# Moving the second residual of w2 and the sums of the tokens from VectorE to GpSimd, and one small product ahead

## The diff under test

The subtraction that makes `w2l` in steps 1 to 23 and the four sums of token blocks for the second and third block of tokens move from VectorE to GpSimd. The sums come in steps 3 to 6 of a block in place of steps 1 and 2. The last residuals `bl` of a new block of tokens (products 5 and 6) are made at the end of the last step before it, in place of after the first `sum_c` of the new one. `up` of the last attention item goes ahead of `product(0, 6)`; it was behind `product(1, 0)`. The two semaphores for `w2l` become one, and the waits are renumbered to match.

```diff
@@ the queue of loads
             for n in range(2, NN):
                 sp.wait_ge(w1_lo, NQ * (n - 1))
                 load_w1(n)
-                if n == 2:
-                    sp.wait_ge(w2_first_lo, 2)
-                else:
-                    sp.wait_ge(w2_lo, 2 * (n - 2))
+                sp.wait_ge(w2_lo, 2 * (n - 1))
                 load_w2(n)
                 if n == 3:
                     sp.wait_ge(u_done, 2 * NI)
@@ GpSimd
+            def token_sum(t, s):
+                a, b = ((u_block(t, 0, 1), u_block(t, 0, 0)), (u_block(t, 1, 1), tsum(t)[:, 0, :, :]),
+                        (u_block(t, 1, 1), u_block(t, 0, 1)), (u_block(t, 1, 0), tsum(t)[:, 1, :, :]))[s]
+                if s == 0:
+                    pool.wait_ge(u_done, 2 * NI if t else 2 * PAIRS)
+                    if t:
+                        pool.wait_ge(b_lo, NQ * t)
+                if s == 1 or s == 3:
+                    pool.wait_ge(t_sum, 4 * t + (s + 1) // 2)
+                nc.gpsimd.tensor_tensor(tsum(t)[:, s, :, :], a, b, ALU.subtract).then_inc(t_sum, 1)
...
+            def rest_w2(n, h):
+                pool.wait_ge(w2_hi, 2 * n + h + 1)
+                nc.gpsimd.tensor_tensor(w2l[h][:, :], w2raw[n % 2][:, h, :], raw(w2h[h])[:, :],
+                                        ALU.subtract).then_inc(w2_lo, 1)
...
-            for t in range(NT - 1):
-                rstds(t)
+            for t in range(NT):
+                for j in range(NP):
+                    n = t * NP + j
+                    if n > 1:
+                        rest_w2(n - 1, 1)
+                    if n:
+                        rest_w2(n, 0)
+                    if t and j == 2:
+                        rstds(t - 1)
+                    if t < NT - 1 and 3 <= j <= 6:
+                        token_sum(t + 1, j - 3)
+            rest_w2(NN - 1, 1)
             rstds(NT - 1)
@@ VectorE
                     sum_c(n, 0)
-                    if t and j == 0:
-                        rest_b(t, range(5, NQ))
                     if n == 0:
                         xn_rest(NI - 1, 1)
-                    if n > 1:
-                        rest_w2(n - 1, 1)
                     weight_sums(n + 1, range(0, 3))
...
-                    else:
-                        rest_w2(n, 0)
                     rest_hid(n, 2)
...
                     if final:
-                        rest_b(t + 1, range(2, 5))
-                    elif t < NT - 1 and 1 <= j <= 2:
-                        token_sums(t + 1, range(2 * j - 2, 2 * j))
+                        rest_b(t + 1, range(2, NQ))
...
-            rest_w2(NN - 1, 1)
             add_x2(NT - 1, range(CT))
@@ TensorE
                 if c == 0:
                     pe.wait_ge(hid_lo, 3 * n + 2 + h)
-                    if n == 0:
-                        pe.wait_ge(w2_first_lo, h + 1)
-                    else:
-                        pe.wait_ge(w2_lo, 2 * n + h - 1)
+                    pe.wait_ge(w2_lo, 2 * n + h + 1)
...
             product(0, 5)
+            up(NI - 1)
             product(0, 6)
...
                     product(n, 0)
-                    if n == 1:
-                        up(NI - 1)
                     for q in range(1, 7):
```

More of the change, by code:

```diff
@@ L215, in retention_mlp_spatial_gating_kernel @@
         w2_lo = sem("w2_lo")
-        w2_first_lo = sem("w2_first_lo")
         pr_done = sem("pr_done")
@@ L456, in _ @@
                     first_weight_rest(range(4, NQ))
-                    first_rests_w2()
+                    rest_w2(0, 0)
+                    rest_w2(0, 1)
                 elif i == 5:
-                    first_token_sums()
+                    for q in range(4):
+                        token_sum(0, q)
                 elif i == 6:
@@ L672, in round_v @@
                     act.wait_ge(vn_done, CT * (NT - 1))
-                    act.wait_ge(w2_lo, 2 * NN - 2)
+                    act.wait_ge(w2_lo, 2 * NN)
                 if m == CT:
@@ L798, in rest_w1 @@
                                             ALU.subtract).then_inc(w1_lo, 1)
[L800 to L814, removed]
             def rest_b(t, qs):
```

## The program it belongs to

```python
# attention: B=2, H=8, S=768, D=64
state = gamma * state + einsum('bhd,bhe->bhde', k[:, :, t], v[:, :, t])
y[:, :, t] = scale * einsum('bhd,bhde->bhe', q[:, :, t], state)
x = y.transpose(0, 2, 1, 3).reshape(B, S, 512)
# mixer: token mixing of rank 32, then an MLP 512 -> 2048 -> 512
h = x.transpose(0, 2, 1) @ U @ V
u = x + h.transpose(0, 2, 1)
x = u + maximum(u @ w_ch1, 0) @ w_ch2
# gated MLP: 512 -> 1024, half of it normalised and mixed over the 768 tokens
h = maximum(x @ w_in, 0)
u, v = h[..., :512], h[..., 512:]
v_n = (v - mean(v)) / sqrt(var(v) + 1e-6)
v_s = einsum('ts,bsd->btd', w_spatial, v_n) + b_spatial[None, :, None]
out = (u * v_s) @ w_out
```

## The kernel as it stood

| what | value |
|---|---|
| time, median of 3 (lowest to highest) | 478.41 us (477.96 to 478.69) |
| profiled execution | 478.69 us, span 476.8 us |
| TensorE (PE) busy | 467.6 us, 98% |
| VectorE (DVE) busy | 318.0 us, 67% |
| ScalarE (ACT) busy | 233.2 us, 49% |
| GpSimd (POOL) busy | 53.7 us, 11% |
| granted TensorE clock | 1.00 |
| PE waits for DVE, all of `hl` L838 and `c` L830 | 0.7 us and 0.8 us, one wait each |
| PE waits for ACT `p` L549 | 1.4 us in two waits, the longer 0.8 us |
| DVE, 46 subtractions `w2l` (L802) | 31.4 us, 684 ns each |
| PE idle, 130 to 400 us of the span | 0 us |

### Its profile

How to read it: one execution, slowest core, us unless ns; L and a number is a source line. 1 busy time by engine, 2 the same in 40 slices (tenths; PEclk the granted TensorE clock), 3 DMA queues, 4 the chain that set the end, 5 groups by cost and what they waited for, 6 DMA issues and landing times.

```text
span 476.8 us, 8542 instructions
## 1 busy us (share of the span) xinstructions
PE 467.6 (98%) x3176; PEld 418.0 (88%) x3176; DVE 318.0 (67%) x697; ACT 233.2 (49%) x540; POOL 53.7 (11%) x56
## 2 busy tenths in 40 slices
PE   8999998999999999999999999999999999999997
PEld 5788897988999988888999988888998889999997
DVE  4788978878889977653779965743755684611630
ACT  1666745556667554533557644544543732222112
POOL 2278960000000000100000000100000050000000
PEclk9999999999999999999999999999999999999999
DMA  8989801362222322201222412210215200011003
GB/s 278 405 296 307 290 3 45 135 219 89 88 90 90 99 78 90 88 21 69 89 89 89 135 42 89 90 54 37 88 45 229 91 0 1 1 68 66 1 0 133
DMA packets 19929, 50.31 MB, mean 106 GB/s; under 512 B 1456, under 2 KB 3120, under 8 KB 18608
## 3 DMA queue, kind: packets, MB, share of 16 engines
q1 hardware_dynamic: 19472, 49.24, 30.0%
q10 hardware_dynamic: 416, 0.53, 0.4%
HBM read 46.61 MB, written 3.15 MB: 104 GB/s over the span
## 4 chain that ended last, share of the span: by engine, by line
PE 92%; DMA 4%; DVE 2%; ACT 1%; issue 1%; DVEq 0%; ACTq 0%
PE bank L1265 10%; PE bank L1177 9%; PE bank L1175 9%; PE bank L1178 9%; PE bank L1156 8%; PE bank L1158 8%; PE bank L1159 8%; PE bank L1280 7%; PE bank L1025 3%; PE bank L1217 2%; PE bank L1216 2%; PE bank L1215 2%; DMA w1raw<-w 2%; PE bank L1070 2%; PE bank L1064 2%; DMA tab<-decay 2%
## 5 line engine op out<-in xcount | busy, mean ns | idle before, releaser
L1156 PE MATMUL bank<-bh,w1c 128*128 128x256 f32 x336 | 94.8, 282 | 3.0 <-ACT p L549 1.4
L1159 PE MATMUL bank<-bh,w1c 128*128 128x256 f32 x336 | 94.7, 282 | 0.0
L1158 PE MATMUL bank<-bl,w1c 128*128 128x256 f32 x336 | 94.6, 282 | 0.0
L1177 PE MATMUL bank<-hl,w2h 128*128 128x512 f32 x192 | 75.9, 396 | 0.0
L1175 PE MATMUL bank<-hh,w2h 128*128 128x512 f32 x192 | 75.8, 395 | 0.0
L1178 PE MATMUL bank<-hh,w2l 128*128 128x512 f32 x192 | 74.7, 389 | 0.0
L1156 PEld LDWEIGHTS bank<-bh,w1c 128*128 128x128 f32 x336 | 63.5, 189 | 10.3 <-DVE w1c L797 2.8
L830 DVE TENSOR_TENSOR c<-bank,p 128x256 f32<-128x256 f32 x72 | 30.5, 424 | 60.0 <-PE bank L1159 45.3
L1158 PEld LDWEIGHTS bank<-bl,w1c 128*128 128x128 f32 x336 | 63.4, 189 | 5.5
L1159 PEld LDWEIGHTS bank<-bh,w1c 128*128 128x128 f32 x336 | 63.4, 189 | 0.0
L549 ACT ACTIVATE p<-bank 128x256 f32<-128x256 f32 x72 | 27.5, 382 | 43.6 <-PE bank L1159 42.3
(11 more groups left out here) (120 smaller groups left out, 906.4 us busy)
## 6 DMA issues: line engine op xcount, KB each, us to landing
w1raw<-w SPq DMA_DIRECT2D x24, 512.0 KB, 5.1
w2raw<-w SPq DMA_DIRECT2D x24, 512.0 KB, 4.0
att<-attn SPq DMA_DIRECT2D x7, 1152.0 KB, 7.4
att<-attn SPq DMA_DIRECT2D x10, 384.0 KB, 5.5
out_T<-stage SPq DMA_DIRECT2D x7, 384.0 KB, 2.3
wsp_raw<-w_sp SPq DMA_DIRECT2D x1, 2304.0 KB, 8.2
winraw<-w_in SPq DMA_DIRECT2D x1, 2048.0 KB, 10.7
tab<-decay SPq DMA_DIRECT2D x7, 258.0 KB, 4.4
```

The lines of the kernel that those rows point to most:

```text
L1156: mm(o, w1c[k][:, 0, q, s], bh[:, q, c, :], start=(opens and c == 0), stop=False, skip_group_check=True)
L1158: mm(o, w1c[k][:, 0, q, s], bl[:, q, c, :], start=False, stop=False, skip_group_check=True)
L1159: m = mm(o, w1c[k][:, 1, q, s], bh[:, q, c, :], start=False, stop=(c == 1), skip_group_check=True)
L1177: mm(ch_ps[c][:, :], w2h[h][:, s], hl[k][:, h, :], start=False, stop=False, skip_group_check=True)
```

## Forecast, written ahead of the run

The prediction took TensorE, busy 467.6 of 476.8 us, to bound the kernel. It summed 478.4 + 0.6 (late load) + 0.0 - 0.0 = 479.0 us, range 478.2 to 480.2.

## Measured

Change in run time: +0.59%.

The changed kernel takes 481.59 us against 478.41 us (median; ratio 1.0059, 95% interval 1.0041 to 1.0078). By the medians it is slower by 3.2 us, outside the predicted range. One of the five timed executions behind 481.59 us took 2615.54 us and is counted in that median; the ratio is of the fast runs alone and comes to 2.8 us (2.0 to 3.7).

The account below looks back on a forecast made before the run.

Parts of the forecast that it names:

- VectorE gets some 34 us of relief, but TensorE does not wait for it, so the gain is nothing.: Whole kernel: the change takes some 34 us off VectorE, for which TensorE does not wait, so it gains nothing.
- GpSimd's subtraction still comes in time.: In a plain step, `w2l` on GpSimd takes 1.57 us, not 0.68, with some 1.2 us of slack before TensorE.
- The strongest way to slower is that GpSimd's subtraction gets longer beside VectorE, or that the bunched residuals hold up the first sum at the borders: 482 us.: GpSimd misses 1.2 us slack in many steps, or `sum_c` waits at borders: about 482 us; slower by over 0.2%: chance 0.30.
- The moved `up` comes back as a longer wait.: Step 0: `up` fills the 0.8 us wait for `c`; about 0.5 us comes back waiting for `hl`, net 0.0.
- The late load slides with the issue: +0.6 us.: Loads `w2raw`, `winraw`, `w1raw` are issued 0.4 to 1.0 us later; TensorE's wait until 103.10 slides too, adding 0.6 us.

## Looking back

### Why the prediction was wrong

The main cause: a VectorE instruction that reads two tensors in SBUF and a GpSimd instruction that reads its own there block each other. At the two borders, where a new block of tokens begins (steps 8 and 16 of the 24), this blocked time added to two instructions that the change had put ahead of an urgent sum. TensorE stood still for 1.62 and 1.53 us there, and the two steps grew by 3.6 us together.

The step that failed is the first one below: the prediction took the durations of VectorE's remaining instructions as given, and its sum held no cost for the borders. By the traces the differences are +3.62 us at the borders, -1.02 us in step 3 where +0.6 us was put, +0.16 us in step 7, and -0.24 us from the start of the last step to the end, +2.5 us in all.

- **"VectorE gets some 34 us of relief, but TensorE does not wait for it, so the gain is nothing."** Right that there was no gain, wrong in both halves of the reason. VectorE lost 54 instructions, 36.9 us by their old durations, and its busy time only went from 318.0 to 316.9 us, since others got longer: the weight sums `wsum` from `w1raw` 418 to 767 ns on the mean, the residuals `winl` 683 to 1513 ns, the residuals `bl` from `u` 684 to 1048 ns. And TensorE did wait for it, at the borders. I took the durations of the instructions that stay as given, and looked only at how long the moved one would take on its new engine. The trace of the kernel before could have warned me: four `vn` beside a GpSimd subtraction took 1.51 us each in it, the eight others 0.54 us.
- **"GpSimd's subtraction still comes in time."** Right. It takes 1.40 us on the mean, and the profile shows no wait of TensorE for `w2l`. Nearly all steps have the same length to 0.02 us in both kernels.
- **"The strongest way to slower is that GpSimd's subtraction gets longer beside VectorE, or that the bunched residuals hold up the first sum at the borders: 482 us."** This was the side on which it ended, at 481.59 us, but as two ways apart. GpSimd's own length made no wait for `w2l`. The bunching mattered only with the blocking. With the new order of the residuals alone, in the kernel before, the border steps grew by 0.15 us together (478.54 us). With the GpSimd work as changed but the old order they grew by 1.0 us (478.44 us, level with the kernel before because step 3 was 0.78 us shorter). With both, the first sum of a block came 3.0 us later within its step, against a slack of 1.33 us, and they grew by 1.86 and 1.76 us. That the 482 us come so near is in part luck, since they count no gain in step 3.
- **"The moved `up` comes back as a longer wait."** Right. The wait for `c` in step 0 fell from 0.85 to 0.49 us, and the next one, for `hl` in step 1, rose from 0.71 to 1.07 us. Steps 0 and 1 take 19.91 us before and 19.90 us after.
- **"The late load slides with the issue: +0.6 us."** The slide was right (the issue came 0.48 us later, within the 0.4 to 1.0 us), the consequence had the wrong sign. The load of `w1raw` was ready 1.0 us earlier within the schedule, and step 3 took 10.56 us, not 11.58. With all subtractions on VectorE and only the issue put 0.84 us later step 3 took 10.96 us. The load's length isn't a constant that one may add to its issue.

That the blocking is the cause, and not a way in which the profile draws busy engines, is shown by two kernels that keep the changed order. With GpSimd made to wait for the first sum at the borders, nothing else, the kernel took 479.05 us, 2.5 us less. With its subtractions of the last step before a border cut to 8 columns it took 477.90 us, and steps 8 and 16 took 10.70 and 10.58 us. TensorE's work is the same in all of them.

The Trainium skill has the rule, in "SBUF — State Buffer", section "Who interferes with whom": a VectorE instruction with two SBUF inputs and a GpSimd instruction that reads SBUF exclude each other for the whole instruction, and the later one waits. This case's traces agree with it for the subtractions over 512 columns: `bl` of 0.68 us lasted 1.78 us and ended 0.54 us after GpSimd's end. They do not show it for every GpSimd instruction: beside `rstd`, over 128x4 elements and 1.2 us long, six VectorE instructions with two SBUF inputs kept their 0.42 to 0.43 us. The same section says that a VectorE instruction with at most one SBUF input is free of it (outside the faster modes), and the traces agree: the sum `c`, which reads a PSUM bank and one tensor in SBUF, took 0.41 us in the middle of GpSimd's instruction. `vn`, a multiply-subtract by scalars with one tensor input, rose from 543 to 808 ns on the mean; the section names `tensor_scalar` among those that can enter such a faster mode and then contend, and no run here shows which mode it was in.

What stays open: why the later loads were faster was not settled. Nor was why the end of the kernel, from the start of the last step, is 0.24 us shorter. The 0.16 us in step 7 (all kernels with `w2l` on GpSimd have it, none of the others) were not tested, but the traces fit the blocking: a blocked `wsum` held up ScalarE's `w1c`, and the copy `p` behind it ended 6.22 us after the start of the step in place of 5.58, while product 5, which needs it, began at 6.36 in place of 6.35, and the next product 0.08 us late.

### What to carry to other kernels

Before an instruction goes from VectorE to GpSimd, look at what VectorE runs beside it: if that reads two tensors in SBUF, count the whole length of the one instruction as possible delay of the other, and ask which waiting sum or copy stands behind. If it must be moved, let it run beside VectorE instructions that read PSUM, or make GpSimd wait for the urgent one; here one added wait took the kernel from 481.59 to 479.05 us. And don't put ready but unhurried work in front of what the critical engine waits for, even when the slack covers it alone: the slack may already be someone else's.

### What the runs showed of the hardware

- A blocked instruction shows as busy, not as idle, so that moved work can leave the busy time of its old engine unchanged (318.0 and 316.9 us). The sign is the mean of a group that moved with unchanged shape, or a maximum far over the median.
- After the blocking the later instruction still needs most of its own time: `bl` ended 0.54 us (0.68 us when free) and `wsum` 0.29 us (0.42 us when free) after GpSimd's end. In the changed kernel's trace all 32 VectorE instructions with two SBUF inputs that began beside a GpSimd subtraction over 512 columns did so, and none of the 31 with one input in PSUM got longer.
- A GpSimd instruction over 128x4 elements (`rstd`, 1.2 us long) did not block: six VectorE instructions with two SBUF inputs beside it kept 0.42 to 0.43 us.
- GpSimd is blocked by VectorE as well: a subtraction over 8 columns took 0.20 us alone and 0.70 us beside a running `bl`.
- In five traces with the loads of step 3 issued 3.2 to 3.6 us after the start of step 2, that of `winraw` (2 MB) took 9.2 to 9.6 us to land, and in the two with 2.7 us 10.7 and 11.0 us. Why is open.
